# A gated scan and two expert layers in one kernel: joined activations in the scan, moved fold products and early maxima in the routing

### What is the reference?

```python
# 1. gated scan over 5056 steps of 2 sequences
a_base = sigmoid(a_param)
a_t    = exp(8 * sigmoid(r_gate) * log(a_base))
gated  = sqrt(max(1 - a_t * a_t, 1e-6)) * sigmoid(i_gate) * x
h[t]   = a_t[t] * h[t-1] + gated[t]
# 2. experts by capacity: the (token, expert) logits in falling order; a token goes to the
#    first expert that has room (N // 8 tokens each)
logits = h @ w_gate
out[e's tokens] = relu(h @ w1[e]) @ w2[e]
# 3. experts by similarity
logits = normalize(y) @ normalize(expert_emb).T / tau
out[e's tokens] = softmax weight * (relu(y @ w1[e]) @ w2[e])
```

### What was edited?

In the scan, a whole chunk's exponentials are taken per half of the channels (1024 tokens each, two instead of four) after both tanhs of both halves; one square covers the chunk, and the input gate's tanh is written to where the gated input will stand, so that the buffer `th` goes and one VectorE instruction makes the gate of both channel halves. The last chunk keeps its order by halves. In the routing the 48 fold steps get an explicit order: products stand behind the pools (two in each of the four), one in an early round of each of the two searches, a few after the last pass and behind the ranks; rounds without a product get 3 or 5 padding matmuls. Padding before the lists falls from 20 to 4 matmuls and before the second layer rises from 32 to 46. The reductions for the largest and smallest logit take the first nine chunks between the last row copies, and only the last chunk behind them.

```diff
@@ -203,7 +203,6 @@
         q_sb = parts["q"].rearrange("p (b h c) -> p b h c", b=2, h=HB)
         gx_sb = parts["gx"].rearrange("p (b h c) -> p b h c", b=2, h=HB)
         h_sb = parts["h"].rearrange("p (h c) -> p h c", h=HB)
-        th_i = parts["th"].rearrange("p (b c) -> p b c", b=2)
         assert NS % 2 == 0
         rows_w = [w2room[:, 0:CHUNK * HB * RW],
                   w1room[:, 0:CHUNK * HB * RW]]
@@ -220,26 +219,37 @@
         FOLDS = E * PARTS
         FOLD_STEPS = FOLDS + FOLDS // 2
         assert PARTS == 4
-        at = 2
+        TURN_STEPS, MINE_STEPS, POOL_STEPS = ["", "TD"] + ["TT"] * CUTS, ["T", "T"] + [""] * CUTS, ["DTDT"] * CUTS
+        ROUND_STEPS = [["T", "D", "", ""], ["T", "D", ""]]
+        LAST_STEPS, FOUND_STEPS, LIST_STEPS = "TTD", "TDTTD", "TTDTTD"
+        steps, at = "TT", 2
         AFTER_TURN, AFTER_MINE, AFTER_ROUND, AFTER_POOL = [], [], [], []
+
         for k in range(PASSES):
-            AFTER_TURN.append(at + (2 if k > 0 else 0))
-            AFTER_MINE.append(AFTER_TURN[k] + (2 if k > 0 else 2))
-            AFTER_ROUND.append([AFTER_MINE[k] + 1 * (i + 1) - (i == ROUNDS_OF[k] - 1) * 0
-                                for i in range(ROUNDS_OF[k] if k < SEARCHES else 0)])
-            AFTER_POOL.append(AFTER_ROUND[k][-1] if k < SEARCHES else AFTER_MINE[k] + 3)
-            at = AFTER_POOL[k]
-        AFTER_LAST = at + 3
-        assert AFTER_LAST <= FOLD_STEPS
+            for table, work in ((AFTER_TURN, TURN_STEPS[k]), (AFTER_MINE, MINE_STEPS[k])):
+                steps += work
+                table.append(len(steps))
+            AFTER_ROUND.append([])
+            if k < SEARCHES:
+                for work in ROUND_STEPS[k]:
+                    steps += work
+                    AFTER_ROUND[k].append(len(steps))
+            else:
+                steps += POOL_STEPS[k - SEARCHES]
+            AFTER_POOL.append(len(steps))
+        steps += LAST_STEPS
+        AFTER_LAST = len(steps)
+        steps += FOUND_STEPS
+        AFTER_FOUND = len(steps)
+        steps += LIST_STEPS
+        assert len(steps) == FOLD_STEPS and steps.count("T") == FOLDS
+        for n, what in enumerate(steps):
+            turns, dots = steps[:n].count("T"), steps[:n].count("D")
+            assert turns >= 2 * dots + 2 if what == "D" else turns < 2 * dots + 4
 
         def fold_step(n):
 
-            if n < 2:
-                return "turn", n
-            m = (n - 2) // 3
-            if n >= FOLD_STEPS - 1 or n % 3 == 0:
-                return "dots", m
-            return "turn", 2 * m + 2 + (n % 3 == 1)
+            return ("turn" if steps[n] == "T" else "dots"), steps[:n].count(steps[n])
         after_slots = arena.shape[1] - P
         w2en = arena[:, after_slots - E * FC * E:after_slots].rearrange("p (x c e) -> p x c e", x=E, c=FC)
         y_dots = bank(5, SUB).rearrange("p (s c) -> p s c", s=SUB)
@@ -695,14 +705,18 @@
                 act.wait_ge(r_T, u + HB)
                 act.activation(decay, banks[:, 0:2, 0:w], ACT.Tanh, scale=0.5).then_inc(r_free, HB)
                 act.wait_ge(i_T, u + HB)
-                act.wait_ge(x_free, u + HB)
-                act.activation(th_i[:, :, 0:w], banks[:, 2:4, 0:w], ACT.Tanh, scale=0.5).then_inc(i_free, HB)
-                act.wait_ge(r_free, u + 2 * HB)
+                act.activation(gx_sb[:, par, :, c0:c0 + w], banks[:, 2:4, 0:w], ACT.Tanh, scale=0.5).then_inc(i_free, HB)
+
+            def decays(s, par, c0, w, units):
+                act.wait_ge(r_free, units)
                 for hf in range(HB):
-                    act.activation(decay[:, hf, :], decay[:, hf, :], ACT.Exp,
-                                   bias=ap_sb[:, 4, hf:hf + 1], scale=ap_sb[:, 4, hf:hf + 1]).then_inc(decay_done, 1)
-                act.wait_ge(decay_done, u + HB)
-                act.activation(q_sb[:, par, :, c0:c0 + w], decay, ACT.Square).then_inc(square_done, 1)
+                    decay = a_sb[:, par, hf, c0:c0 + w]
+                    act.activation(decay, decay, ACT.Exp, bias=ap_sb[:, 4, hf:hf + 1], scale=ap_sb[:, 4, hf:hf + 1]
+                                   ).then_inc(decay_done, 1)
+
+            def squares(par, c0, w, decays):
+                act.wait_ge(decay_done, decays)
+                act.activation(q_sb[:, par, :, c0:c0 + w], a_sb[:, par, :, c0:c0 + w], ACT.Square).then_inc(square_done, 1)
 
             def root(par, c0, w, squares):
                 act.wait_ge(square_done, squares)
@@ -712,13 +726,19 @@
             def stage(s, par, tiles):
                 if not (isinstance(s, int) and s == 0):
                     act.wait_ge(scan_done, 2 * s)
-                for j, n in loads(tiles):
-                    half(s, par, j, n)
                 if isinstance(s, int) and s == NS - 1:
                     for j, n in loads(tiles):
-                        root(par, j * LW, n * P, CHUNK // LOAD * s + j + 1)
+                        half(s, par, j, n)
+                        decays(s, par, j * LW, n * P, units_before(s) + (j + 2) * HB)
+                        squares(par, j * LW, n * P, HB * (s + j + 1))
+                    for j, n in loads(tiles):
+                        root(par, j * LW, n * P, s + j + 1)
                 else:
-                    root(par, 0, CW, CHUNK // LOAD * (s + 1))
+                    for j, n in loads(tiles):
+                        half(s, par, j, n)
+                    decays(s, par, 0, CW, units_before(s + 1) + HB)
+                    squares(par, 0, CW, HB * (s + 1))
+                    root(par, 0, CW, s + 1)
 
             chunks(act, stage)
             act.wait_ge(act_step, 3)
@@ -1080,13 +1100,15 @@
                     pe.matmul(o[:, 0:3:2], same_half[:, :], count4[:, 0:2], start=False, stop=True
                               ).then_inc(summed, 1)
                     fold_steps(AFTER_ROUND[k][i])
+                    if "D" not in ROUND_STEPS[k][i]:
+                        keep_busy(3 if ROUND_STEPS[k][i] else 5, 1)
             pe.wait_ge(refused_made, PASSES)
             turn_refused()
             fold_steps(AFTER_LAST)
 
             pe.wait_ge(found_made, 1)
             pe.matmul(bank(7)[:, 0:E + 1], onesb[:, :], found9, start=True, stop=True).then_inc(found_summed, 1)
-            fold_steps(FOLD_STEPS)
+            fold_steps(AFTER_FOUND)
             wait_alone(pe, (inexact_set, 1))
             again = pe.value_load(inexact[0:1, 0:1], min_val=0, max_val=1)
             with pe.If(again > 0):
@@ -1111,12 +1133,13 @@
                                    start=True, stop=True)
                 mm.then_inc(ranks_out, 1)
 
+            fold_steps(FOLD_STEPS)
             pe.wait_ge(en_summed, 1)
             for c in range(FC):
                 mm = pe.transpose(bank(2)[:, c * E * E:(c + 1) * E * E], en_rows[:, c * P:(c + 1) * P],
                                   ident[0:E * E, 0:E * E])
             mm.then_inc(en_turned, 1)
-            keep_busy(20, 3)
+            keep_busy(4, 3)
 
             for c, (t0, n) in enumerate(PICKS):
                 pe.wait_ge(pick_in, 2 * (c + 1))
@@ -1233,7 +1256,7 @@
             experts(pe, 0, expert1)
             keep_busy(5)
             ranks(BL1 + 1)
-            keep_busy(32)
+            keep_busy(46)
             turn_x(1, 0, xrow)
             pe.wait_ge(plan_made, 1)
 
@@ -1337,15 +1360,15 @@
 
             later_constants()
 
-            def gate(s, par, j, n, hf):
+            def gate(s, par, j, n):
 
                 u = units_before(s) + j * HB
                 c0, w = j * LW, n * P
                 dve.wait_ge(i_free, u + 2 * HB)
-                dve.wait_ge(x_T, u + hf + 1)
-                dve.scalar_tensor_tensor(out=gx_sb[:, par, hf, c0:c0 + w], in0=th_i[:, hf, 0:w], scalar=1.0,
-                                         in1=bank(4 + hf)[:, 0:w], op0=ALU.add, op1=ALU.mult
-                                         ).then_inc(x_free, 1)
+                dve.wait_ge(x_T, u + HB)
+                dve.scalar_tensor_tensor(out=gx_sb[:, par, :, c0:c0 + w], in0=gx_sb[:, par, :, c0:c0 + w], scalar=1.0,
+                                         in1=ps.rearrange("p (b c) -> p b c", c=512)[:, 4:6, 0:w], op0=ALU.add,
+                                         op1=ALU.mult).then_inc(x_free, HB)
 
             def scan_input(s, par, tiles):
                 w = tiles * P
@@ -1395,14 +1418,12 @@
                 if earlier:
                     scan_input(s - 1, 1 - par, CHUNK)
                     scan_half(s - 1, 1 - par, CHUNK, 0)
-                for hf in range(HB):
-                    gate(s, par, j0, n0, hf)
+                gate(s, par, j0, n0)
                 if earlier:
                     copy_rows(s - 1, 1 - par, CHUNK, 0, 1)
                     scan_half(s - 1, 1 - par, CHUNK, 1)
                     copy_rows(s - 1, 1 - par, CHUNK, 1, 3)
-                for hf in range(HB):
-                    gate(s, par, j1, n1, hf)
+                gate(s, par, j1, n1)
                 if earlier:
```

(15 more changed lines are left out.)

### Where does the old version spend its time?

The page is one execution under the profiler, slowest core; times in us unless marked ns, Lnnn a source line. Parts: engine busy times, 40 slices in busy tenths (PEclk is TensorE's granted clock), DMA queues, the critical chain, the costliest instruction groups (busy, mean ns, idle before and its releaser), DMA issues.

```text
span 1298.1 us, 27137 instructions
## 1 busy us (share of the span) xinstructions
PE 1193.3 (92%) x9013; PEld 1102.9 (85%) x9015; DVE 757.6 (58%) x1912; ACT 701.9 (54%) x1199; POOL 375.3 (29%) x523
## 2 busy tenths in 40 slices
PE   3877667789999999999999998999999999999997
PEld 3766633269999999999999996899999999999996
DVE  4899877766665666566666665453444535334332
ACT  6999654236666767576666673243443434334332
POOL 0000000035444454444544421322322222223222
PEclk8999889899999999999999999999999999999999
DMA  6798453022222222222313107231222313111111
GB/s 238 248 319 308 171 191 99 32 82 70 75 78 76 74 79 73 80 74 74 105 51 106 49 26 204 85 104 45 77 88 90 109 47 109 44 41 41 45 45 40
DMA packets 59436, 129.62 MB, mean 100 GB/s; under 512 B 7782, under 2 KB 34671, under 8 KB 59344
## 3 DMA queue, kind: packets, MB, share of 16 engines
q1 hardware_dynamic: 40128, 75.13, 17.4%
q0 software_dynamic: 18224, 53.02, 12.7%
q10 hardware_dynamic: 992, 0.28, 0.1%
HBM read 95.14 MB, written 35.10 MB: 100 GB/s over the span
## 4 chain that ended last, share of the span: by engine, by line
PE 80%; DVE 9%; issue 5%; ACT 2%; DMA 1%; SPq 1%; DVEq 0%; POOL 0%; ACTq 0%; POOLq 0%
PE ps L1155 12%; PE ps L1159 12%; PE ps L1156 12%; PE ps L1194 12%; PE ps L1179 6%; PE ps L1180 6%; PE ps L1178 6%; PE ps L1193 5%; PE ps L1141 3%; PE ps L1021 2%; DVE arena L1346 1%; PE ps L931 1%; PE ps L1197 1%; PE ps L947 1%; PE ps L939 1%
## 5 line engine op out<-in xcount | busy, mean ns | idle before, releaser
L1155 PE MATMUL ps<-xTh,w1h 128*128 128x256 f32 x1312 | 375.4, 286 | 4.7 <-issue 2.8
L1159 PE MATMUL ps<-xTl,w1h 128*128 128x256 f32 x1312 | 371.9, 283 | 0.2 <-DVE xTl L1759 0.2
L1156 PE MATMUL ps<-xTh,w1l 128*128 128x256 f32 x1312 | 371.7, 283 | 0.0
L1876 DVE SCALAR_TENSOR_TENSOR hidl<-ps,hidh 128x512 fp32r<-128x512 f32 x328 | 225.6, 691 | 224.5 <-ACT hidh L808 223.3
L808 ACT ACTIVATE hidh<-ps 128x512 fp32r<-128x512 f32 x328 | 194.9, 595 | 243.5 <-PE ps L1159 243.5
L1155 PEld LDWEIGHTS ps<-xTh,w1h 128*128 128x128 f32 x1312 | 251.3, 192 | 5.6 <-issue 3.2
L1156 PEld LDWEIGHTS ps<-xTh,w1l 128*128 128x128 f32 x1312 | 251.8, 192 | 1.7
L1159 PEld LDWEIGHTS ps<-xTl,w1h 128*128 128x128 f32 x1312 | 251.7, 192 | 0.4 <-DVE xTl L1759 0.4
L1194 PE MATMUL ps<-w2hl,hidh 128*128 128x512 f32 x672 | 239.0, 399 | 1.4 <-DVE hidl L1876 1.4
L1178 PE MATMUL ps<-w2hl,hidh 128*128 128x264 f32 x640 | 184.8, 289 | 0.0
L1179 PE MATMUL ps<-w2hl,hidh 128*128 128x264 f32 x640 | 182.8, 286 | 0.0
(11 more groups left out here) (344 smaller groups left out, 1772.7 us busy)
## 6 DMA issues: line engine op xcount, KB each, us to landing
w1room<-in_moe_w_dram SPq DMA_DIRECT2D x16, 1024.0 KB, 5.1
w2room<-in_moe_w_dram SPq DMA_DIRECT2D x16, 1024.0 KB, 5.6
w1room<-y_rows POOLq DMA_DIRECT2D x43, 258.0 KB, 3.1
arena<-in_r_gate_dram SPq DMA_DIRECT2D x19, 512.0 KB, 5.1
arena<-in_i_gate_dram SPq DMA_DIRECT2D x19, 512.0 KB, 6.1
arena<-in_x_dram SPq DMA_DIRECT2D x19, 512.0 KB, 7.0
arena<-in_moe_w_dram SPq DMA_DIRECT2D x8, 1024.0 KB, 5.3
h_rows<-w2room POOLq DMA_DIRECT2D x5, 1024.0 KB, 7.3
```

What stands on the lines that cost most here:

```text
L1155: pe.matmul(o, wh, xTh[:, hf, :], start=(hf == 0), stop=False)
L1156: pe.matmul(o, wl, xTh[:, hf, :], start=False, stop=False)
L1159: mm = pe.matmul(o, wh, xTl[:, hf, :], start=False, stop=(hf == HB - 1))
L1876: dve.scalar_tensor_tensor(out=hidl[:, 2 * fp:2 * fp + 2, :].rearrange("p c t -> p (c t)"), in0=bank(fp), scalar=0.0, in1=hidh[:, 2 * fp:2 ...
```

### How fast was the old version?

| what | value |
|---|---|
| median of 3 runs | 1299.06 us (1298.47 to 1301.54) |
| the profiled execution, its span | 1299.91 us, 1298.1 us |
| TensorE / VectorE / ScalarE busy in the span | 1193.3 / 757.6 / 701.9 us |
| scan | start to about 159 us |
| routing and lists | about 163 to 280 us |
| the two expert layers | about 280 to 790 us and 790 us to the end |

### What did the forecast say?

ScalarE was taken to bound the scan at 13.4 us a chunk, VectorE and DMA close behind. Gains of 4 (scan), 1.1 (maxima), 2 (routing) and 0.5 us (padding) sum to 7.6 us, so 1291.5 us, within 1285 to 1297.

### What happened to the run time?

Slower: a run takes 0.86% more time than it did.

The changed kernel takes 1310.88 us (median of 5 runs, 1308.58 to 1313.63) against 1299.22 us before; the ratio is 1.0086, 95% interval 1.0067 to 1.0105. It is slower by 11.7 us. The profiled execution has a span of 1309.4 us against 1298.1 us.

What follows compares the result with a forecast made beforehand.

Steps and rivals of the forecast that it cites:

- 5.1 us were forecast: Scan and maxima together: 4 us gained in the scan, 1.1 us by the shrunken last reductions.
- 2 us were to be won: Routing: about 4 us of VectorE's waits go, about 2 us come back, leaving a gain of 2 us.
- The products in the pools and the steps ahead of the ranks give about 2 us back: Routing: two products per pool beside VectorE's 4.5 us and five steps ahead of the ranks cost about 2 us.
- It would end slower if the products in the pools ran at half clock: Slow case: 3.4 us per product delays four passes by about 3 us, scan gains nothing: about 1304 us; slower 0.04.
- About 4 us of VectorE's waits for TensorE can go: Routing: of VectorE's waits of 4.7 us (L1662) and 3.3 us (L1520), about half is needed matmuls; about 4 us can go.
- The scan gains 4 us: Scan: 6.3 us gained over eight chunks, less about 1.5 us in the first chunk and about 1 us of tanh waits.
- 0.79 us forecast: Scan, per chunk: two 1024-wide exponentials for four 512-wide save 0.68 us, one joined square saves 0.11 us.
- about 1 us in all for this: Scan: the second tanh follows so early that it may wait for PE's transposes, costing about 1 us in all.
- the first chunk was to lose 1.5 us: Scan: the first half's exponentials can no longer run while the second half loads, costing about 1.5 us.
- The maxima shrink by 1.1 us: After the last logits: two reductions of 0.81 and 0.72 us shrink to the last eight columns, saving 1.1 us.
- The longer padding may win 0.5 us: Ahead of the second layer: longer padding still ends before its rows arrive and may hold the clock, gaining 0.5 us.

### Why was the prediction wrong?

The prediction was 1291.5 us, faster by 0.6%; the kernel takes 1310.88 us against 1299.22 us, slower by 0.9%. The main cause is the place of the w2 fold products in the routing. In the traces TensorE works in program order, so a product put into a gap holds up whatever stands behind it when the gap is shorter. In each of the four pool passes what stands behind is the "refused turn", the matmul that turns the refused tokens for VectorE to read. Behind each pool there are now two products (D) and two transposes (T) in the order D, T, D, T, with a copy by ScalarE in between. They took 7.5 us from the end of the pool's matmul to the refused turn (195.3 to 202.8 us in the first pass), and VectorE's work on the pool about 4.6 us. The first of the products ran at half clock in three passes (3.68 us, at a granted clock of 0.50, the lower of TensorE's two levels, against 1.93 us at 1.00). VectorE's wait for the refused turns grew from 3.3 to 13.9 us, and the four passes from 46.6 to 55.0 us. With one of the two products moved ahead of the pool, all else as changed, the wait was 3.3 us and the kernel took 1300.75 us (ratio to before 1.0019 against 1.0086); with the whole order of the fold steps put back it took 1296.63 us (ratio 0.9994).

By stretches of the traces: the scan and the maxima won 5.7 us where 5.1 us were forecast, the routing and the lists lost 13.5 us where 2 us were to be won, and behind the lists 3.5 us were lost where 0.5 us were to be won.

Point by point:

- *The products in the pools and the steps ahead of the ranks give about 2 us back.* This is the step that failed. They cost 8.4 us in the four passes and 3.5 us between the last refused turn and the ranks. The prediction set two products beside VectorE's 4.5 us, but did not name the two transposes and the wait of 0.69 us for ScalarE's copy, and its sum took full clock. At full clock D, T, D, T with the copy is 5.6 us by the trace (196.94 to 202.50 us with padding matmuls ahead that held the clock), so the pool was over-full from the start. Of the 3.5 us ahead of the ranks, 1.6 us went where the same steps ran at full clock (11.7 us from the last refused turn to the ranks, 13.3 us as changed, 9.7 us before); no run changed these steps alone.
- *It would end slower if the products in the pools ran at half clock.* That was named as the other side, and it is what happened: in three of the four passes the first product took about 3.7 us, in the other 2.9 us. With padding in the idle gaps ahead of them, so that the granted clock stayed at 1.00, all took 1.93 us, the wait fell from 13.9 to 6.3 us and the kernel took 1303.07 us. Of the 10.6 us by which the wait had grown, 7.6 us were clock and 3.0 us number of steps. The four passes took 46.5 us then, as before (46.6 us): the 3.0 us are made up by a shorter wait for the open tokens, the next point. The Trainium skill ("TensorE: Matmul & The Clock Gate", section "What's actually happening") says that the throttled clock is the default and activity lifts it; the trace agrees, with 3.68 us at a granted clock of 0.50 for a product behind two idle gaps of 1.8 us and 1.93 us at 1.00 for the next. The trace of before had both speeds in it, about 3.5 us for four of the 16 products (3.41 us for one on the chain) and 1.93 us for the others; the change left the two gaps ahead of each pool without products, and so made the slow one the rule there. The prediction's figure for this case was 1304 us, with the scan gaining nothing. The scan did gain, and the kernel was still 6.9 us slower than that; the prediction does not show the sum behind the figure. The delay of the passes, put at about 3 us, was 2.1 us for each of the four.
- *About 4 us of VectorE's waits for TensorE can go.* 2.2 us went: the wait for the turn of the open tokens (each token's best expert of those left) fell from 4.7 to 2.2 us, the one for the sums of the search rounds rose from 3.3 to 3.6 us. The prediction looked only at waits that existed and not at the one that the moved work would create.
- *The scan gains 4 us.* It gained 4.0 us in the changed kernel's trace, and 2.3 to 3.6 us in the four other traces with the same scan. Scan and maxima alone, with the old fold order and the old padding, took 1294.65 us (ratio 0.9971, 0.9962 to 0.9981), a gain of 3.9 us. The agreement at 4 us is luck, since the terms were off. The exponentials and squares did shrink as forecast, by 0.80 us a chunk (0.79 us forecast). But the tanhs grew by 0.53 us a chunk, of which 0.32 us are a wait of the second half's tanh for TensorE's transposes; the prediction had about 1 us in all for this, and over eight chunks it is 4.2 us. So a chunk's period fell by 0.27 us and not by 0.8 us. On the other side, the first chunk was to lose 1.5 us, and its root came 0.9 us earlier (its table load at 25.30 us instead of 26.24 us). What the prediction did not count: in the kernel before, ScalarE waited 2.20 us in the first chunk and 0.80 us in the third for VectorE to free the buffer `th`, which the change does away with; in the first chunk it now waits 1.94 us for TensorE's transposes instead. Three quarters of the 4.0 us are eight chunks at 0.27 us and the third chunk, which had been 0.9 us longer than the rest before. The four other traces gain less because one or two early chunks in each are longer by 1.0 to 1.7 us, with waits for TensorE's transposes.
- *The maxima shrink by 1.1 us.* About right; from the last root to the keys 1.7 us went, in the four other traces 1.5 to 1.7 us.
- *The longer padding may win 0.5 us.* Not shown. With 46 and with 32 padding matmuls the stretch behind the lists took 1026.9 and 1026.4 us.

What stays open: behind the lists the changed kernel's trace is 3.5 us longer than that of before, of which 1.5 us are waits at the edges of the first layer's loop and about 1.7 us arise in the first 35 us of the second layer, with a granted clock of 0.86 in one stretch. The kernel with padding in the pool passes has the same code from there on and took 1026.6 us, the one with one product moved 1027.9 us, so no part of the change is shown to cause it. Nor is the new order of the search rounds judged: from the keys to the first pool pass the changed kernel took 27.3 us and the kernel before 26.6 us, but the two kernels with the old order and the new scan 28.2 and 28.4 us.

The scan's figures ask for one remark on reading. A pair of 512-wide exponentials has a mean of 0.810 us each in the groups but stands in the timeline as one stretch of 1.52 us; two 1024-wide ones take 2.37 us. One chunk in the kernel before and in the changed one, from the first tanh on:

```profile
58.52 1.02 ACT L696 ACTIVATE arena<-ps 128x1024 f32<-128x1024 f32 x1
...
60.34 1.52 ACT L702 ACTIVATE arena<-arena,ap_sb 128x512 f32<-128x512 f32 x2
...
62.85 1.01 ACT L696 ACTIVATE arena<-ps 128x1024 f32<-128x1024 f32 x1
...
64.66 1.51 ACT L702 ACTIVATE arena<-arena,ap_sb 128x512 f32<-128x512 f32 x2
...
67.28 1.28 ACT L709 ACT_TABLE_LOAD   x1
```

```profile
56.14 1.02 ACT L706 ACTIVATE arena<-ps 128x1024 f32<-128x1024 f32 x1
...
58.40 1.03 ACT L706 ACTIVATE arena<-ps 128x1024 f32<-128x1024 f32 x1 [0.32 <-PE ps L951]
...
60.30 2.37 ACT L714 ACTIVATE arena<-arena,ap_sb 128x1024 f32<-128x1024 f32 x2
...
64.63 1.28 ACT L723 ACT_TABLE_LOAD   x1
```

From the start of the exponentials to the start of what follows the square, the two halves before take 2.51 and 2.62 us and the whole chunk now takes 4.33 us: 0.80 us less. Neighbours overlap, so a sum of means overstates what a joined instruction saves: by the groups' means the exponentials and squares save about 1.0 us. The Trainium skill ("ScalarE: Activation LUTs", section "What ACT_TABLE_LOAD costs") gives about 93 ns for the overlap of back-to-back activations; here 2 x 0.810 less 1.52 is 0.10 us, which agrees.

### What carries over to other kernels?

Work moved into an engine's gap is free only if all of it, with the waits inside it, ends before the next instruction that someone waits for: size the gap at the clock that the engine will have after its idle time, and look for the wait that the move will create, not only for those it removes. Split long pieces over two gaps of a pass rather than fill one; here moving four of the 16 products, one in each pool pass, was worth 10 us (1310.88 to 1300.75 us). When parts of a change are independent, time them alone: the scan and the maxima were a gain of 3.9 us, hidden under a loss about four times as large (1310.88 us against 1294.65 us).

### What did the runs show of the hardware that was not expected?

A product of the same shape took 1.93 us at a granted clock of 1.00 and up to 3.68 us behind idle gaps of 1.8 us. An idle gap ahead does not settle it: with one product moved ahead of the pool, it took 1.93 us behind a gap of 1.75 us in three passes and 3.50 us behind one of 1.82 us in the other. Which products are hit also shifts between kernels with the same code around them: with the old fold order one product of the last pass took 3.46 us, and with only the later padding changed it took 1.93 us. Such shifts moved the stretch from the keys to the lists' end by 1.8 us between these two kernels (106.5 and 104.7 us), so differences of one or two microseconds in this part say little about the edit.
